# Key-value products of a linear-attention kernel placed in front of the output products, in column tiles of 32

## The chip, the cores and the metric

The kernel runs on one core of a Trainium2 chip. The metric is the device time of one execution in microseconds (us), the median of the runs. Before the change three runs gave a median of 908.3 us (908.1 to 908.41).

## The reference, cut to what matters

A gated linear attention over 4 batches, 8 heads, 768 positions and a head size of 48 feeds two feed-forward layers (384 to 2048 to 384, with a quadratic gate in the first and a leaky gate in the second):

```
for t in range(S):
    state = alpha[:, :, t, :, None] * state + einsum('bhd,bhe->bhde', k[:, :, t], v[:, :, t])
    y[:, :, t] = einsum('bhd,bhde->bhe', q[:, :, t], state)
x = y.transpose(0, 2, 1, 3).reshape(B * S, H * D)
x = gate1(x @ w_in) @ w_out
x = gate2(x @ w2_in) @ w2_out
```

## The kernel before, in words

**Blocks.** The attention is cut into 24 blocks n of 128 positions of one batch (6 chunks by 4 batches, so block n and block n + 4 are neighbours in one batch). Heads go in four pairs g, and each head takes 64 rows, of which 48 are used. For each block TensorE (PE) does four things, all in plain fp32. `turn(n)` (line 638) transposes the scaled keys, `scores(n)` (line 647) multiplies keys and queries, `kv(n)` (line 660) multiplies keys and values into what is added to the state, and `mix(n)` (line 671) makes the output: from block 4 on first the decayed old state times the queries, then the scores times the values. The last four blocks (n from 20) have no `turn` and no `kv`, since nobody reads their state (LAST is 20).

**Tiles of the array.** A product whose stationary operand has 64 columns uses half of the array's 128 columns, and one of 32 columns a quarter; products in different column tiles can run side by side. `kv` uses 8 products with 64 stationary columns, two side by side, and 64 moving columns. In `mix` the first four products of the old state have 64 stationary columns, all that follow have 32, four side by side (a "quad"), with 128 moving columns. The feed-forward products, `turn` and the products of `scores` use all 128 columns (those of `scores` half of the rows).

**Feed-forward.** Two layers of 96 steps G. A step has one `up(G)` (line 594, 18 matmuls of 256 moving columns, weights split into a high and a low part) and, two steps late, one `down(G - 2)` (line 613, 18 matmuls). The loop at line 713 weaves the attention into the first layer, one block per four steps, n = G // 4 + 2: `turn(n)` after `up` where G % 4 is 0, `scores(n)` before `up` where it is 1, `kv(n)` before `up` where it is 2, and `mix(n)` before `up` where it is 3. Blocks 0 and 1 run ahead of the loop (lines 705 to 712). So 18 blocks have their `kv` in the loop (2 to 19), and 20 have the old state in `mix` (4 to 23).

**Other engines.** The order of each engine's work is written out by hand. ScalarE (ACT) computes the gate's first half, the high parts (`x_hi`, `g_hi`, the weights' high parts) and copies the turned keys (`k_step`, line 344). VectorE (DVE) runs the scans of alpha (lines 437 and 450), scales the keys (`kh_step`, line 456), masks the scores (line 464), adds the new key-value product to the state (`add_step`, line 468, three instructions), makes `x_lo` (`x_step`, line 483), and does the gate (`gate_step`, line 499). In the first six steps it also makes the low parts of the first layer's weights (`wi_lo`, line 524), for which `up(2)` to `up(7)` wait. GpSimd (POOL) scales the queries, decays the state and makes `g_lo`; SyncE (SP) issues every DMA. `add_step(n)` waits for `kv_done`; `x_step(n)` waits for ACT's `x_hi`, which waits for the end of `mix(n)`.

Of the kernel before, what the change touches and what calls it, by code (L numbers as in the profile page):

```python
# [5 lines left out]
P = 128  # L6
# [6 lines left out]
PAIRS = H // 2  # L13
# [6 lines left out]
HALF = P // 2  # L20
RUN = P + 1
SPAN = PAIRS * RUN
HEADW = 64
# [15 lines left out]
def build(nc, q, k, v, alpha, w, out):  # L39
    x2_dram = nc.dram_tensor("x2_scratch", (PARTS, P, KD * PT), F32, kind="Internal").ap()  # L40

    with ExitStack() as ctx:
        def sb(name, shape, dt=F32):
            return ctx.enter_context(nc.sbuf_tensor(name, shape, dt))
# [12 lines left out]
        v_in = sb("v_in", [P, 2, H * HEADW])  # L57
# [4 lines left out]
        k_n = sb("k_n", [P, 2, TOK])  # L62
        score = sb("score", [P, 2, 2, TOK])
        state = sb("state", [P, B, PAIRS, STATEW])
        decayed = sb("decayed", [P, 2, PAIRS, STATEW])
# [42 lines left out]
        LAST = BLOCKS - B  # L108

        def q_in(n):  # L110
            return qk_in[:, (n % 2) * 2 * TOK:(n % 2) * 2 * TOK + TOK]
# [7 lines left out]
        def bank(n, j):  # L119
            return acc[:, j, :] if n == 1 else att[:, j, :]  # L120
# [21 lines left out]
        def piece(layer, kind, j):  # L142
            return layer * PIECES + ORDER.index((kind, j))
# [285 lines left out]
        def _(dve):  # L429
            def scan_h(n):  # L430
                dve.wait_ge(alpha_loaded[n % 2], 16 * (n // 2 + 1))
                if n >= 1:
                    dve.wait_ge(kh_ready, n)
                    dve.wait_ge(seed_ready, n)
                if n - 1 >= B:
                    dve.wait_ge(dec_ready, n - B)
                nc.vector.tensor_tensor_scan(h_t[:, 1:SPAN + 1][:, ::-1], a_in[:, n % 2, 1:SPAN + 1][:, ::-1],  # L437
                                             seed_h[:, 1:SPAN + 1][:, ::-1], 0.0, ALU.mult,
                                             ALU.add).then_inc(h_scanned, 1)
                dve.wait_ge(h_scanned, n + 1)  # L440
                if n >= 1:
                    dve.wait_ge(g_scanned, n)
                nc.vector.reciprocal(by_pair(seed_g[:])[:, :, 0], by_pair(h_t[:, 1:SPAN + 1])[:, :, 0]).then_inc(
                    seed_ready, 1)
# [23 lines left out]
            def add_step(n):  # L468
                dve.wait_ge(kv_done, n + 1)
                dve.wait_ge(state_added, 3 * n)  # L470
                if n >= B:
                    dve.wait_ge(dec_ready, n - B + 1)
                old = decayed[:, n % 2] if n >= B else state[:, n % B]
                new = state[:, n % B]
                kv = att[:, 2, 0:PAIRS * HEADW].rearrange("d (g e) -> d g e", g=PAIRS)
                nc.vector.tensor_tensor(new[0:HALF, :, 0:32], kv[0:HALF, :, 0:32], old[0:HALF, :, 0:32],
                                        ALU.add).then_inc(state_added, 1)
                nc.vector.tensor_tensor(new[HALF:P, :, 32:64], kv[HALF:P, :, 0:32], old[HALF:P, :, 32:64],
                                        ALU.add).then_inc(state_added, 1)
                nc.vector.tensor_tensor(new[:, :, 64:96], kv[:, :, 32:64], old[:, :, 64:96],  # L480
                                        ALU.add).then_inc(state_added, 1)
# [17 lines left out]
            def gate_step(G):  # L499
                dve.wait_ge(v_ready, G + 1)  # L500
                nc.vector.tensor_tensor(hid[:, G % 2, :], hid[:, G % 2, :], act_v[:, G % 2, :],  # L501
                                        ALU.max).then_inc(t_ready, 1)
                dve.wait_ge(t_ready, G + 1)
                if G >= 2:
                    dve.wait_ge(g_lo_ready, G - 1)
                nc.vector.scalar_tensor_tensor(g_f[:, G % 2, :], act_v[:, G % 2, :], 1.0, hid[:, G % 2, :],  # L506
                                               ALU.min, ALU.mult).then_inc(g_ready, 1)
# [41 lines left out]
            for G in range(LAYER):  # L549
                n = G // 4 + 2  # L550
                if G % 4 == 0:
                    gate_step(G)
                    if n + 1 < BLOCKS:
                        scan_h(n + 1)
                if G % 4 == 1:
                    if n < BLOCKS:
                        mask_step(n)
                    gate_step(G)
                    if n + 1 < BLOCKS:
                        scan_g(n + 1)  # L560
                if G % 4 == 2:
                    if n < LAST:
                        add_step(n)
                    gate_step(G)
                    if n + 1 < BLOCKS:
                        kh_step(n + 1)
                if G % 4 == 3:
                    if n < BLOCKS:
                        x_step(n)
                    gate_step(G)  # L570
                if G < 6:
                    split_lo(piece(0, WI, G + 2))
                if G > LAYER - STEPS:
                    split_lo(piece(1, WI, G - 1 - (LAYER - STEPS)))
                if G == LAYER - STEPS + 3:
                    x2_step(PARTS)
# [10 lines left out]
            last = (2 * PARTS - 1) % 2  # L587
# [5 lines left out]
        def _(pe):  # L593
# [66 lines left out]
            def kv(n):  # L660
                pe.wait_ge(kn_ready, n + 1)
                pe.wait_ge(v_loaded[n % 2], 16 * (n // 2 + 1))
                for g in range(PAIRS):
                    for hd in range(2):
                        at = (2 * g + hd) * HEADW
                        last = nc.tensor.matmul(bank(n, 2)[hd * HALF:(hd + 1) * HALF, g * HEADW:(g + 1) * HEADW],  # L666
                                                k_n[:, n % 2, at:at + HEADW], v_in[:, n % 2, at:at + HEADW],
                                                start=True, stop=True)
                last.then_inc(kv_done, 1)

            def mix(n):
                pe.wait_ge(masked, 2 * (n + 1))
                pe.wait_ge(v_loaded[n % 2], 16 * (n // 2 + 1))
                opened = set()

                def into(part, k, lhsT, rhs, quads, stop):
                    start = not opened & set(quads)
                    opened.update(quads)
                    return nc.tensor.matmul(bank(n, 0)[part, k * P:(k + 1) * P], lhsT, rhs, start=start, stop=stop,  # L679
                                            skip_group_check=True)  # L680

                if n >= B:
                    pe.wait_ge(dec_ready, n - B + 1)
                    for g in range(PAIRS):
                        at = (g % 2) * HALF
                        into(slice(at, at + HALF), g // 2, decayed[:, n % 2, g, 0:64], q_in(n)[:, g * P:(g + 1) * P],
                             (at // 32, at // 32 + 1), False)
                    for g in range(PAIRS):
                        into(slice(g * 32, (g + 1) * 32), 2, decayed[:, n % 2, g, 64:96],
                             q_in(n)[:, g * P:(g + 1) * P], (g,), False)  # L690
                for k in range(2):
                    for quad in range(4):
                        g, hd = 2 * k + quad // 2, quad % 2
                        at = (2 * g + hd) * HEADW
                        into(slice(quad * 32, (quad + 1) * 32), k, v_in[:, n % 2, at:at + 32],
                             score[:, n % 2, hd, g * P:(g + 1) * P], (quad,), True)
                for hd in range(2):
                    for g in range(PAIRS):
                        at = (2 * g + hd) * HEADW + 32
                        last = into(slice(g * 32, (g + 1) * 32), 2, v_in[:, n % 2, at:at + 32],  # L700
                                    score[:, n % 2, hd, g * P:(g + 1) * P], (g,), hd == 1)
                last.then_inc(y_done, 1)
# [3 lines left out]
            scores(0)  # L706
            turn(1)
            kv(0)
            scores(1)
            mix(0)  # L710
            kv(1)
            mix(1)
            for G in range(2 * LAYER):
                n = G // 4 + 2
                if n < BLOCKS:
                    if G % 4 == 1:
                        scores(n)
                    if G % 4 == 2 and n < LAST:
                        kv(n)
                    if G % 4 == 3:  # L720
                        mix(n)
                up(G)
                if G % 4 == 0 and n < LAST:
                    turn(n)
                if G >= LAG:
                    down(G - LAG)
# [46 lines left out]
```

## Time and profile before

| what | value |
|---|---|
| median of 3 runs | 908.3 us (908.1 to 908.41) |
| the profiled execution, its own time | 908.5 us |
| span of the profiled execution | 906.7 us |
| granted TensorE clock | 0.9 of full speed or more in every one of the page's 40 slices |
| PE busy | 98% |
| DVE, ACT, POOL busy | 47%, 35%, 24% |

The profile is one execution. PE is its matmuls and PEld the weight loads that run beside them. An fp32 product leaves two records on PE (`kv` has 8 products and x16 records), a feed-forward matmul leaves one. A matmul's record is as long as its way through the array (about 0.27 us), so neighbours overlap. What counts for the time is the distance from one start to the next.

### The profile page before, as it was taken

What the parts mean: (1) busy time and instruction counts of PE and PEld (TensorE: products, weight loads), DVE (VectorE), ACT (ScalarE), POOL (GpSimd) and SP (SyncE); (2) the same over time, 40 slices, a digit from 0 to 9 for tenths busy, and PEclk for the clock granted to TensorE, in tenths of its full rate; (3) what the DMA queues carried; (4) which work ended last, traced back from release to release, by engine and by line L of the source; (5) the groups of instructions that cost most, each with busy time, mean ns of one, the idle gap of its engine ahead of it and who ended that gap; (6) DMA issues with size and microseconds to landing.
All of it is one profiled execution on the core that took longest, in us unless ns stands there. A gap on an engine that the chain in (4) does not pass through costs nothing.

```text
span 906.7 us, 20378 instructions
## 1 busy us (share of the span) xinstructions
PE 891.0 (98%) x8784; PEld 868.8 (96%) x8784; DVE 429.1 (47%) x637; ACT 319.8 (35%) x505; POOL 221.6 (24%) x167
## 2 busy tenths in 40 slices
PE   5899999999999999999999999999999999999998
PEld 4799999999999999999999999999999999999998
DVE  6985555555554555555436633333333333323332
ACT  3643233232333332333336633323333333333332
POOL 4783334333333333334325800000000000000000
PEclk9999999999999999999999999999999999999999
DMA  7622121221211121212412401101101100110000
GB/s 244 242 86 76 48 66 58 67 66 56 80 48 66 48 66 59 65 48 65 138 45 87 141 1 36 35 1 36 36 1 36 36 23 15 37 35 1 18 19 18
DMA packets 23994, 53.28 MB, mean 59 GB/s; under 512 B 2656, under 2 KB 3040, under 8 KB 23904
## 3 DMA queue, kind: packets, MB, share of 16 engines
q1 hardware_dynamic: 23904, 51.98, 17.5%
q8 instruction: 69, 1.13, 0.5%
q14 instruction: 21, 0.17, 0.1%
HBM read 42.53 MB, written 9.44 MB: 57 GB/s over the span
## 4 chain that ended last, share of the span: by engine, by line
PE 96%; DVE 2%; issue 1%; ACT 0%; DVEq 0%
PE hid L607 44%; PE acc L627 43%; PE att L679 4%; PE att L656 3%; PE att L666 1%; PE att L643 1%; DVE h_t L437 0%; DVE wi_lo L524 0%; PE acc L656 0%; DVE qk_in L456 0%; DVE hid L501 0%; DVE g_t L450 0%; DVE score L464 0%; PE acc L643 0%; ACT act_v L332 0%
## 5 line engine op out<-in xcount | busy, mean ns | idle before, releaser
L607 PE MATMUL hid<-x_hi,wi_hi 128*128 128x256 f32 x1152 | 325.2, 282 | 4.9 <-DVE wi_lo L524 3.5
L627 PE MATMUL acc<-g_hi,wo_hi 128*128 128x256 f32 x1152 | 319.7, 278 | 0.0
L607 PE MATMUL hid<-x_hi,wi_lo 128*128 128x256 f32 x1152 | 318.6, 277 | 0.0
L607 PE MATMUL hid<-x_lo,wi_hi 128*128 128x256 f32 x1152 | 318.5, 277 | 0.0
L627 PE MATMUL acc<-g_lo,wo_hi 128*128 128x256 f32 x1152 | 318.1, 276 | 0.0
L627 PE MATMUL acc<-g_hi,wo_lo 128*128 128x256 f32 x1152 | 318.0, 276 | 0.0
L607 PEld LDWEIGHTS hid<-x_hi,wi_hi 128*128 128x128 f32 x1152 | 216.2, 188 | 13.6 <-issue 9.8
L627 PEld LDWEIGHTS acc<-g_hi,wo_hi 128*128 128x128 f32 x1152 | 216.3, 188 | 0.2 <-DVE g_lo L518 0.2
L607 PEld LDWEIGHTS hid<-x_lo,wi_hi 128*128 128x128 f32 x1152 | 216.4, 188 | 0.0
L607 PEld LDWEIGHTS hid<-x_hi,wi_lo 128*128 128x128 f32 x1152 | 216.4, 188 | 0.0
L627 PEld LDWEIGHTS acc<-g_lo,wo_hi 128*128 128x128 f32 x1152 | 216.3, 188 | 0.0
L627 PEld LDWEIGHTS acc<-g_hi,wo_lo 128*128 128x128 f32 x1152 | 216.3, 188 | 0.0
L295 POOL TENSOR_TENSOR g_lo<-g_f,g_hi 128x512 fp32r<-128x512 f32 x96 | 136.7, 1424 | 279.6 <-ACT g_hi L342 279.3
L342 ACT ACTIVATE g_hi<-g_f 128x512 fp32r<-128x512 f32 x192 | 121.4, 632 | 190.6 <-DVE g_f L506 126.8
L512 DVE TENSOR_TENSOR g_f<-hid,act_v 128x512 f32<-128x512 f32 x96 | 66.4, 691 | 254.8 <-ACT act_v L335 254.8
L501 DVE TENSOR_TENSOR hid<-hid,act_v 128x512 f32<-128x512 f32 x96 | 67.1, 699 | 168.1 <-ACT act_v L332 168.1
L332 ACT ACTIVATE act_v<-hid,half_bias 128x512 f32<-128x512 f32 x96 | 66.1, 689 | 165.8 <-PE hid L607 165.7
L335 ACT ACTIVATE act_v<-hid 128x512 f32<-128x512 f32 x96 | 57.4, 598 | 188.2 <-PE hid L607 188.2
L506 DVE SCALAR_TENSOR_TENSOR g_f<-act_v,hid 128x512 f32<-128x512 f32 x96 | 66.0, 687 | 3.3
L518 DVE TENSOR_TENSOR g_lo<-g_f,g_hi 128x512 fp32r<-128x512 f32 x96 | 65.4, 681 | 0.1
L301 POOL TENSOR_TENSOR wo_lo<-raw,wo_hi 128x768 fp32r<-128x768 f32 x16 | 32.6, 2035 | 8.2 <-ACT wo_hi L153 8.1
L437 DVE TENSOR_TENSOR_SCAN h_t<-a_in,seed_h 128x516 f32<-128x516 f32 x24 | 33.5, 1396 | 1.7 <-DMA a_in<-alpha_dram 1.6
(68 smaller groups left out, 469.4 us busy)
## 6 DMA issues: line engine op xcount, KB each, us to landing
raw<-w_dram SPq DMA_DIRECT2D x32, 384.0 KB, 4.5
a_in<-alpha_dram SPq DMA_DIRECT2D x24, 258.5 KB, 3.0
qk_in<-k_dram SPq DMA_DIRECT2D x24, 256.0 KB, 2.6
qk_in<-q_dram SPq DMA_DIRECT2D x24, 256.0 KB, 2.7
v_in<-v_dram SPq DMA_DIRECT2D x24, 256.0 KB, 2.9
x_scratch<-o_sb SPq DMA_DIRECT2D x12, 384.0 KB, 3.6
qk_in<-x_scratch SPq DMA_DIRECT2D x12, 384.0 KB, 3.3
out_dram<-o_sb SPq DMA_DIRECT2D x11, 384.0 KB, 2.6
```

The lines of the kernel that those rows point to most:

```text
L295: nc.gpsimd.tensor_tensor(g_lo[:, G % GB, :], g_f[:, G % 2, :], g_hi[:, G % GB, :].bitcast(F32), ALU.subtract).then_inc(g_lo_ready, 1)
L332: nc.scalar.activation(act_v[:, G % 2, :], hid[:, G % 2, :], ACT.Relu, bias=half_bias[:], scale=0.5).then_inc(v_ready, 1)
L335: nc.scalar.activation(act_v[:, G % 2, :], hid[:, G % 2, :], ACT.Copy, scale=0.01).then_inc(v_ready, 1)
L342: nc.scalar.activation(g_hi[:, G % GB, :], g_f[:, G % 2, :], ACT.Copy).then_inc(g_hi_ready, 1)
L437: nc.vector.tensor_tensor_scan(h_t[:, 1:SPAN + 1][:, ::-1], a_in[:, n % 2, 1:SPAN + 1][:, ::-1], seed_h[:, 1:SPAN + 1][:, ::-1], 0.0, ALU. ...
L501: nc.vector.tensor_tensor(hid[:, G % 2, :], hid[:, G % 2, :], act_v[:, G % 2, :], ALU.max).then_inc(t_ready, 1)
L506: nc.vector.scalar_tensor_tensor(g_f[:, G % 2, :], act_v[:, G % 2, :], 1.0, hid[:, G % 2, :], ALU.min, ALU.mult).then_inc(g_ready, 1)
L512: nc.vector.tensor_tensor(g_f[:, G % 2, :], hid[:, G % 2, :], act_v[:, G % 2, :], ALU.max).then_inc(g_ready, 1)
L518: nc.vector.tensor_tensor(g_lo[:, G % GB, :], g_f[:, G % 2, :], g_hi[:, G % GB, :].bitcast(F32), ALU.subtract).then_inc(g_lo_ready, 1)
L607: last = nc.tensor.matmul(hid[:, G % 2, sub * PT:(sub + 1) * PT], wt[:, f, s * P:(s + 1) * P], x[:, part % 2, f, :], start=(f == 0 and n = ...
L627: last = nc.tensor.matmul(acc[:, o, 0:PT], wt[:, 2 * j + sub, o * P:(o + 1) * P], g[:, G % GB, sub * PT:(sub + 1) * PT], start=(j == 0 and ...
L679: return nc.tensor.matmul(bank(n, 0)[part, k * P:(k + 1) * P], lhsT, rhs, start=start, stop=stop, skip_group_check=True)
```

## The change: what it does

In `kv`, each of the 8 products with 64 stationary columns becomes two with 32 (16 products, 32 records, in quads). In `mix`, each of the 4 products with 64 stationary columns becomes two with 32. `kv(n)` moves from the step with G % 4 = 2 to the one with G % 4 = 3, directly in front of `mix(n)`, and on DVE `add_step(n)` moves from before `gate_step` of G % 4 = 2 to before `x_step(n)` of G % 4 = 3. No transfer, buffer or semaphore is added.

```diff
                 if G % 4 == 2:
-                    if n < LAST:
-                        add_step(n)
                     gate_step(G)
                     if n + 1 < BLOCKS:
                         kh_step(n + 1)
                 if G % 4 == 3:
+                    if n < LAST:
+                        add_step(n)
                     if n < BLOCKS:
                         x_step(n)
                     gate_step(G)
...
                 for g in range(PAIRS):
-                    for hd in range(2):
-                        at = (2 * g + hd) * HEADW
-                        last = nc.tensor.matmul(bank(n, 2)[hd * HALF:(hd + 1) * HALF, g * HEADW:(g + 1) * HEADW],
-                                                k_n[:, n % 2, at:at + HEADW], v_in[:, n % 2, at:at + HEADW],
+                    for quad in range(4):
+                        at = (2 * g + quad // 2) * HEADW
+                        rows = at + (quad % 2) * 32
+                        last = nc.tensor.matmul(bank(n, 2)[quad * 32:(quad + 1) * 32, g * HEADW:(g + 1) * HEADW],
+                                                k_n[:, n % 2, rows:rows + 32], v_in[:, n % 2, at:at + HEADW],
                                                 start=True, stop=True)
...
                     pe.wait_ge(dec_ready, n - B + 1)
-                    for g in range(PAIRS):
-                        at = (g % 2) * HALF
-                        into(slice(at, at + HALF), g // 2, decayed[:, n % 2, g, 0:64], q_in(n)[:, g * P:(g + 1) * P],
-                             (at // 32, at // 32 + 1), False)
+                    for k in range(2):
+                        for quad in range(4):
+                            g, hd = 2 * k + quad // 2, quad % 2
+                            into(slice(quad * 32, (quad + 1) * 32), k, decayed[:, n % 2, g, hd * 32:(hd + 1) * 32],
+                                 q_in(n)[:, g * P:(g + 1) * P], (quad,), False)
...
                     if G % 4 == 1:
                         scores(n)
-                    if G % 4 == 2 and n < LAST:
-                        kv(n)
                     if G % 4 == 3:
+                        if n < LAST:
+                            kv(n)
                         mix(n)
                 up(G)
```

## Rows read from the trace of the kernel before

**Rows 1.** The page: its span, and part 1, busy time of each engine.
```profile
span 906.7 us, 20378 instructions
PE 891.0 (98%) x8784; PEld 868.8 (96%) x8784; DVE 429.1 (47%) x637; ACT 319.8 (35%) x505; POOL 221.6 (24%) x167
```

**Rows 2.** Busy time by stretch: stretch, its us, busy us by engine, PEclk, DMA share, GB/s.
```profile
41.00:471.00 430.00, 430.00 (x4656) 411.31 (x4655) 235.09 (x365) 138.79 (x219) 165.13 (x129) 1.00 0.21 67
```

**Rows 3.** Chain that ended last, 250 to 300 us: start us, us, what.
```profile
257.94 2.04 PE acc L627 x18
259.98 0.61 PE att L666 x16
...
262.85 2.04 PE acc L627 x18
264.89 1.82 PE att L679 x48
...
268.97 2.04 PE acc L627 x18
...
273.06 0.44 PE att L643 x4
```

**Rows 4.** Instructions in order of time, PE, around one kv: start us, us, instruction.
```profile
280.66 0.28 PE L627 MATMUL acc<-g_hi,wo_lo 128*128 128x256 f32 x1
280.87 0.69 PE L666 MATMUL att<-v_in,k_n 128*64 128x64 f32 x16
281.48 0.38 PE L607 MATMUL hid<-x_hi,wi_hi 128*128 128x256 f32 x1
281.70 0.28 PE L607 MATMUL hid<-x_lo,wi_hi 128*128 128x256 f32 x1
```

**Rows 5.** The same view, around one mix with the old state (block 14).
```profile
285.78 1.01 PE L679 MATMUL att<-qk_in,decayed 128*64 128x128 f32 x16
286.61 1.06 PE L679 MATMUL att<-score,v_in 128*32 128x128 f32 x32
287.60 0.39 PE L607 MATMUL hid<-x_hi,wi_hi 128*128 128x256 f32 x1
```

**Rows 6.** The same view, around the mix of block 3, without the old state.
```profile
55.81 1.08 PE L679 MATMUL att<-score,v_in 128*32 128x128 f32 x32
56.82 0.39 PE L607 MATMUL hid<-x_hi,wi_hi 128*128 128x256 f32 x1
```

**Rows 7.** The same view at single instants: the records in flight, oldest start first.
```profile
281.03 0.40 PE L666 MATMUL att<-v_in,k_n 128*64 128x64 f32 x8
281.20 0.34 PE L666 MATMUL att<-v_in,k_n 128*64 128x64 f32 x6
...
285.94 0.50 PE L679 MATMUL att<-qk_in,decayed 128*64 128x128 f32 x6
286.05 0.38 PE L679 MATMUL att<-qk_in,decayed 128*64 128x128 f32 x3
...
286.61 0.51 PE L679 MATMUL att<-score,v_in 128*32 128x128 f32 x12
287.05 0.51 PE L679 MATMUL att<-score,v_in 128*32 128x128 f32 x12
...
55.81 0.31 PE L679 MATMUL att<-score,v_in 128*32 128x128 f32 x3
```

**Rows 8.** Groups by line and shape: busy us, mean ns, idle before.
```profile
L666 PE MATMUL att<-v_in,k_n 128*64 128x64 f32 x304 | 13.5, 233 | 0.0
L679 PE MATMUL att<-score,v_in 128*32 128x128 f32 x736 | 25.2, 279 | 0.0
```

**Rows 9.** PE and DVE in order of time, early in the first layer.
```profile
40.78 0.36 PE L607 MATMUL hid<-x_hi,wi_hi 128*128 128x256 f32 x1 [0.90 <-DVE wi_lo L524]
...
35.18 0.28 DVE L476 TENSOR_TENSOR state<-att,state 64x128 f32<-64x128 f32 x1
36.02 0.69 DVE L501 TENSOR_TENSOR hid<-hid,act_v 128x512 f32<-128x512 f32 x1
38.58 2.05 DVE L524 TENSOR_TENSOR wi_lo<-raw,wi_hi 128x768 fp32r<-128x768 f32 x1
```

**Rows 10.** DVE in order of time, in one steady block (block 13).
```profile
264.95 0.68 DVE L456 TENSOR_TENSOR qk_in<-qk_in,h_t 128x512 f32<-128x512 f32 x1
267.29 0.56 DVE L487 TENSOR_TENSOR x_lo<-att,x_hi 128x384 fp32r<-128x384 f32 x1 [1.66 <-ACT x_hi L363]
```

## Prediction

> **What bounds the kernel now.** I read the page first: PE is busy 98% of the span, no other engine more than half [rows 1]. Busy time alone could hide stalls, so the stretches come next: from 41 to 471 us, where the first layer and the attention run, PE is busy 430.00 of 430.00 us at a granted clock of 1.00 [rows 2], which is the upper of its two levels, 2.4 GHz. So from 41 us on a microsecond taken out of PE's stream is a microsecond off the end, as long as no other engine falls behind. The chain that ended last shows what a block costs on PE. A step of `down` and `up` alone lasts 273.06 - 268.97 = 4.09 us. The step with `kv` lasts 262.85 - 257.94 = 4.91, so `kv` costs 0.82. The step with `mix` lasts 268.97 - 262.85 = 6.12, so `mix` costs 2.03 [rows 3]. Together 2.85 us per block; the chain repeats these pieces from block 4 to block 19.
>
> **Where these 2.85 us go.** The single instants give the pace of the products. In `kv` the records in flight move on by three pairs from 281.03 to 281.20, 0.057 us per pair. In `mix` four quads of 32 columns take 287.05 - 286.61 = 0.44, so 0.11 per quad, and a pair of 64 columns takes the same 0.11 (285.94 to 286.05) [rows 7]. So the time of a group goes by its moving columns, whether two halves or four quarters of the array run side by side.
>
> The eight pairs of `kv` need 8 x 0.057 = 0.46 us; 0.36 of its 0.82 is something else. It stands at the ends: the first record of `kv` starts 0.21 after the last of `down`, where neighbours in `down` and `up` start 0.113 apart (2.04 us for 18 [rows 3]). The eight groups and an exit gap fill 0.61 where 0.46 is work, and the next two matmuls of `up` are 0.22 apart instead of 0.11 [rows 4]. That is about 0.10 in front, 0.15 for the first weight load and the way out, and 0.11 behind. `mix` shows the same gaps, and one more inside: its first 16 records and its last 32 take 1.82 us to the start of `up` [rows 5], the 32 alone in block 3 take 1.01 [rows 6]; the 16 are six groups (four pairs, two quads), 0.66 of work, but cost 0.81. The missing 0.15 is the passage from tiles of 64 columns to tiles of 32. From the quads of the state's products to the quads of the scores' no gap is left over: block 3's 32 records cost 8 x 0.11 = 0.88 plus 0.13. So the gap goes with the width of the tile, and each passage costs PE 0.15 to 0.25 us with its ends.
>
> **The change part by part.**
>
> *`kv` and `mix` on PE, blocks 4 to 19.* Afterwards everything between `down` and `up` is one run of quads. `kv` has 32 records in 8 quads of 64 moving columns, `mix` 56 records in 14 quads (the four pairs become four quads, at the same 0.11). The price of a quad with 64 moving columns stands in no row. From below it is 0.053, the 64-column part of 0.11; from above it is the 0.11 of a quad with 128 columns, if the number of records sets the pace. I take 0.057, the pair with the same columns, since with 128 columns pair and quad agree. Sum: 8 x 0.057 = 0.46, 14 x 0.11 = 1.54, one entry gap 0.10, first load and exit 0.13 as in block 3, and 0.11 behind: 2.34 against 2.85, a gain of 0.51. The same by what goes: 0.36 of `kv` and 0.15 inside `mix`. Sixteen blocks: 8.2 us. What is left open here is a gap between `kv` and `mix`, from 0 to 0.15; I take 0, as between the two kinds of quads inside `mix`.
>
> *Block 3* has no old state: 0.36. *Blocks 20 to 23* have no `kv`: 4 x 0.15 = 0.6.
>
> *Block 2* lies in the stretch where `up` waits for VectorE. `up(4)` starts at 40.78 after 0.90 us of idle time that ends with `wi_lo` (38.58, 2.05 long). In front of that `wi_lo`, `add_step(2)` holds VectorE from 35.18 to 36.02 [rows 9]. It moves behind, and `wi_lo` ends some 0.84 earlier. On PE, `kv(2)` has so far run inside an idle stretch and now costs 0.46 before `up(3)`, of which about 0.15 falls into a wait that `up(3)` had. So `up(4)` can start 0.31 later than PE would be free, at about 40.05: gain 0.7 (bounds 0.3 and 0.9).
>
> *Blocks 0 and 1* run ahead of the loop, where PE waits for other engines; I cost them at 0, with 0.2 either way.
>
> *The move of `kv` by one step* takes 0.82 us of cover from the step with G % 4 = 2 and gives the next one 0.31. `down` uses a gate two steps old, so it has a whole step of 4 us in hand. The waits of `kv(n)` (turned keys copied, v loaded) were met a step earlier. Who waits for `kv_done` later than before: ACT's next `k_step` into the same buffer (two blocks on), SP's `load_v` (which also waits for the end of `mix`, and `mix` ends sooner), and `add_step`. The DMAs and their order stay.
>
> *`add_step` on DVE.* It now waits for `kv_done` in front of `x_step` and the gate. Three instructions of 0.28 us [rows 9] take 0.9. `kv` ends 1.5 us before `mix` does, so they run while DVE has so far stood idle: between the key scaling (264.95, 0.68 long) and `x_lo` (267.29) it waits 1.66 us [rows 10]. `x_lo` still follows ACT's `x_hi`, and `up(G + 1)`, which needs it, starts 4 us after `mix`. Cost 0; if that cover were gone, 0.9 us would meet some 2.9 us of slack.
>
> **Sum.** 8.2 + 0.36 + 0.6 + 0.7 = 9.9 us. The profiled execution took 908.5 (1.8 around its span), the median is 0.2 lower; 908.5 - 9.9 = 898.6, less 0.2: 898.4 us.
>
> **Rivals.**
>
> *The number of records sets the pace of short products.* `kv` doubles its records to 32 with half the work in each. No run of small products is faster than 27 ns a record (0.11 for 4 in `mix`, 0.057 for 2 in `kv` [rows 7]), and the counts bear out the shares (x304 and x736 are 19 blocks of 16 and 23 of 32 [rows 8]; the missing ones write to another tile). If 27 ns is a floor, `kv` takes 0.87 instead of 0.46, a block gains 0.10, and the total is 16 x 0.10 - 0.05 + 0.3 + 0.6 = 2.5: 905.8 us. Against it: three records of a quad are in flight in 0.31 us, each about 0.27 long [rows 7], so their starts are at most 0.02 apart. The Trainium skill, page "TensorEngine Tiling (Array Packing)", section "Instruction Overhead", states a rule of this kind: about 60 cycles per matmul, as much for one column as for 60, so that no tiling should come from a dimension that is small already. As an estimate from that page, 60 cycles at 2.4 GHz are 25 ns, `kv` would take 0.80, and the sum would be 3.7 instead of 9.9. The closer starts above speak against taking it as a floor between neighbouring tiles.
>
> *Slower: quads that read the same moving columns don't run side by side.* In every pair and quad so far each member streams its own columns. After the change quads 0 and 1 both stream one head's v, and in the first state products one pair's q. If two such go one after the other, `kv` takes 16 x 0.057 = 0.92 (0.46 more) and the four state quads 0.44 more. A block then loses 0.39 (16 times: 6.2), block 3 loses 0.10, the last four 0.29 each (1.2), block 2 gains 0.24: 915.6 us. It decides from 0.51 us per block on, so when over half of the overlap of these pairs is lost. For it: no row shows two tiles on one stream. Against: pair and quad at 0.11 show that the number of streams costs nothing.
>
> *The gap doesn't go with the tile's width but with the change from one product to another* (new semaphore waits, other operands). Then the passage inside `mix` stays at 0.15, a like one comes between `kv` and `mix`, and a block gains 0.21: 16 x 0.21 + 0.2 + 0.6 = 4.2, 904.2 us. Against it stands the passage from state quads to score quads without a gap, and `turn`, which follows `up` and costs 0.44 for four records of 0.11 [rows 3].
>
> **How the numbers follow.** Forecast 76%, floor per record 12%, gap stays 5%, shared stream 5%; 2% for a wait early in the layer that eats most of the gain. The forecast's own range is 897.2 (quads at 0.053, block 2 at 0.9, a little at the start) to 901 (a gap of 0.15 between `kv` and `mix` in 17 blocks). To hold 8 in 10 it must take in a part of the floor, such as 20 ns per record (0.64 for `kv`, 3.1 us more): 897.0 to 903.0. A measurement of this kernel can tell about 0.2%, 1.8 us, from no change. Faster by more than that: forecast, floor and staying gap, 0.93. Slower: the shared stream, 0.05. The rest, 0.02.
>
> **What would show it.** Right: `kv` with x32 records directly followed by `mix`, first records 0.48 us apart, no gap at the seam; four steps together 0.51 shorter; the step with G % 4 = 2 at 4.09; DVE's `state` adds before `x_lo`, and no new PE wait behind 41 us. Wrong: `kv` longer than 0.6 us, quads of state products over 0.11 each, or PE waiting for `x_lo` or the gate after the moved add.

## The result, and the profile after

The changed kernel takes 898.43 us, the median of 5 runs (896.5 to 899.05), against 908.3 before (5 runs, 908.1 to 908.46). The ratio is 0.9888, 95% interval 0.9874 to 0.9901. The profiled execution of the changed kernel took 898.43 us itself.

Its page, the span and the busy time of each engine, which answer to [rows 1]:

```profile
span 896.6 us, 21338 instructions
PE 881.1 (98%) x9264; PEld 866.3 (97%) x9264; DVE 430.9 (48%) x637; ACT 319.9 (36%) x505; POOL 221.2 (25%) x167
```

PE has 480 records more (8 for each of 20 blocks' state products, 16 for each of 20 `kv`) and is busy 10 us less. PE is still busy for 98% of a span that is 10.1 us shorter. The chain that ended last, which answers to [rows 3] (start us, us, what):

```profile
252.33 2.04 PE acc L627 x18
254.37 2.04 PE hid L607 x18
256.41 2.04 PE acc L627 x18
258.45 0.58 PE att L667 x32
259.04 1.53 PE att L680 x56
260.56 2.25 PE hid L607 x18
262.82 2.04 PE acc L627 x18
...
276.82 2.04 PE acc L627 x18
```

The step that held `kv` is now bare: 256.41 - 252.33 = 4.08 us. The next holds both and lasts 262.82 - 256.41 = 6.41. Before, the two lasted 4.91 + 6.12 = 11.03 [rows 3]; now they last 10.49, so a block gains 0.54 us. The four steps together take 276.82 - 256.41 = 20.41; before they took 20.96.

The seam itself, from the instructions of PE in order of time; the last two lines are single instants, the records in flight, oldest start first. They answer to [rows 4, 5] and [rows 7]:

```profile
278.59 0.28 PE L627 MATMUL acc<-g_hi,wo_lo 128*128 128x256 f32 x1
278.79 0.65 PE L667 MATMUL att<-v_in,k_n 128*32 128x64 f32 x32
279.26 0.84 PE L680 MATMUL att<-qk_in,decayed 128*32 128x128 f32 x24
279.92 1.06 PE L680 MATMUL att<-score,v_in 128*32 128x128 f32 x32
280.91 0.39 PE L607 MATMUL hid<-x_hi,wi_hi 128*128 128x256 f32 x1
281.13 0.28 PE L607 MATMUL hid<-x_lo,wi_hi 128*128 128x256 f32 x1
...
278.87 0.41 PE L667 MATMUL att<-v_in,k_n 128*32 128x64 f32 x16
278.99 0.41 PE L667 MATMUL att<-v_in,k_n 128*32 128x64 f32 x16
```

`kv` lasts 0.47 us from its first record to the first of `mix` (8 quads), the state products 0.66 (6 quads of 0.11), the scores' 0.99 to `up`, as before. Nothing stands at the seams. Two quads of `kv` take 278.99 - 278.87 in these rounded rows; unrounded it is 0.112, so 0.056 each: the pace of the old pairs, with twice the records. What is left of the gaps is one entry (0.20 from the last `down`), one exit, and one wide distance in `up` (0.22).

VectorE in a steady block, which answers to [rows 10]:

```profile
258.51 0.68 DVE L456 TENSOR_TENSOR qk_in<-qk_in,h_t 128x512 f32<-128x512 f32 x1
259.11 0.28 DVE L476 TENSOR_TENSOR state<-att,decayed 64x128 f32<-64x128 f32 x1
...
259.74 0.29 DVE L480 TENSOR_TENSOR state<-att,decayed 128x128 f32<-128x128 f32 x1
261.15 0.56 DVE L487 TENSOR_TENSOR x_lo<-att,x_hi 128x384 fp32r<-128x384 f32 x1 [1.12 <-ACT x_hi L363]
```

The three adds run behind the key scaling, and `x_lo` still waits 1.12 us for ACT. PE shows no wait behind the first 41 us.

### The profile page after: what moved, and what is told of

Same layout as the page of the kernel before. It is cut to its first block, busy times and chain, and to the rows that moved or that the text cites. A ratio compares the mean times of both kernels' runs of the same rounds, so it can differ in the third digit from the quotient of the medians.

```text
span 896.6 us, 21338 instructions
## 1 busy us (share of the span) xinstructions
PE 881.1 (98%) x9264; PEld 866.3 (97%) x9264; DVE 430.9 (48%) x637; ACT 319.9 (36%) x505; POOL 221.2 (25%) x167
## 4 chain that ended last, share of the span: by engine, by line
PE 98%; DVE 1%; issue 0%; ACT 0%; DVEq 0%
PE hid L607 45%; PE acc L627 44%; PE att L680 4%; PE att L656 3%; PE att L667 1%; PE att L643 1%; DVE h_t L437 0%; PE acc L656 0%; DVE wi_lo L524 0%; PE acc L643 0%; DVE hid L501 0%; ACT act_v L332 0%; DVE qk_in L456 0%; DVE x_lo L487 0%; ACT x_hi L363 0%
```

## The experiments

**What do the gaps go with?** Theory W: with a change of tile width. Rival P: with the change from one product to another. Three kernels take the change apart.

*The move alone.* The changed kernel with the old widths:

```diff
-                    for quad in range(4):
+                    for hd in range(2):
...
-                    for k in range(2):
-                        for quad in range(4):
+                    for g in range(PAIRS):
...
```

> The move alone: kv in front of mix, all tile widths as before. Theory W (a gap of PE goes with a change of tile width): kv and the first state products have the same 64 columns, so no gap at their seam; the passage from 64 to 32 inside mix stays. A block with both gains 0.36 us, block 3 about 0.2, the last four blocks nothing; with the start as in the changed kernel about 6.5 us in all, 901.8 us. Rival P (the gap goes with the change from one product to another): a gap of 0.15 at the seam, 0.21 per block, about 904.2 us.

Measured: 901.39 us (899.92 to 902.33), ratio 0.9927 (0.9915 to 0.9939). PE in order of time:

```profile
280.31 0.69 PE L666 MATMUL att<-v_in,k_n 128*64 128x64 f32 x16
280.83 0.96 PE L679 MATMUL att<-qk_in,decayed 128*64 128x128 f32 x16
281.61 1.06 PE L679 MATMUL att<-score,v_in 128*32 128x128 f32 x32
282.60 0.39 PE L607 MATMUL hid<-x_hi,wi_hi 128*128 128x256 f32 x1
```

From `kv` to the state products are 0.52 us, eight pairs (0.46) and 0.05 by which the second pair of `kv` starts late (0.106 behind the first, where later pairs are 0.058 apart; I put it down to the first weight load): no gap at a seam between two products of one width. The state products take 0.78 for 0.66 of work, so the passage from 64 to 32 is still there. W's time was 901.8, P's 904.2. The chain says the same inside one profile:

```profile
259.79 0.61 PE att L666 x16
...
280.38 0.61 PE att L666 x16
```

Four steps take 20.59 us, 0.37 less than the 20.96 before; W foresaw 0.36, P 0.21.

*The widths alone.* The changed kernel with `kv` and `add_step` back in the step before:

```diff
+                    if G % 4 == 2 and n < LAST:
+                        kv(n)
                     if G % 4 == 3:
-                        if n < LAST:
-                            kv(n)
                         mix(n)
```

> The widths alone: everything in 32 columns, kv and add_step where they were. Theory W: the passage inside mix goes in all 20 blocks with the old state (0.15 each, 3.1 us), kv alone keeps its ends and is 0.03 shorter (0.5 us in 17 blocks): 904.7 us. Rival P: the passage inside mix was not one of width, mix stays at 2.03, about 908 us.

Measured: 909.94 us (908.23 to 910.75, 8 runs), ratio 1.0024 (1.0014 to 1.0034): not faster but a little slower, a miss for both. None of the eight runs comes near W's 904.7. Its chain in one block:

```profile
259.90 0.58 PE att L667 x32
260.48 2.32 PE hid L607 x18
262.80 2.12 PE acc L627 x18
264.92 1.67 PE att L680 x56
266.58 2.32 PE hid L607 x18
268.90 2.12 PE acc L627 x18
271.02 2.12 PE hid L607 x18
```

The gaps did what W says: `mix` takes 1.67 instead of 1.82 [rows 3], `kv` 0.58 instead of 0.61. The time went elsewhere. The `up` and `down` from here to `turn` take 2.32 and 2.12 instead of 2.26 and 2.04. That is 0.06 + 0.08 + 0.06 + 0.08 + 0.07 = 0.35 us per block, 5.6 us in 16 blocks, more than the widths gain. Their matmuls start 0.118 us apart, not 0.113. So that narrower tiles by themselves save time is shown for the gaps, not for the kernel. In the last blocks (21 to 23), where the faster pace holds, its four steps take 19.51 us instead of 19.67 before, the 0.16 that W says.

*`kv` alone back in tiles of 64 columns,* still in front of a `mix` of quads:

```diff
-                    for quad in range(4):
-                        at = (2 * g + quad // 2) * HEADW
-                        rows = at + (quad % 2) * 32
+                    for hd in range(2):
+                        at = (2 * g + hd) * HEADW
...
```

> The changed kernel with kv alone back in tiles of 64 columns, still directly in front of mix, whose products all have 32. Order, products and waits are those of the changed kernel, only kv's width differs. Theory W: a passage from 64 to 32 stands at the seam, 0.15 us in each of 17 blocks, 2.6 us: 901.0 us. Rival P: no difference, 898.4 us.

Measured: 904.93 us (899.12 to 905.77, 11 runs), ratio 0.9955 (0.9938 to 0.9973): a median that neither theory foresaw. Three of the eleven runs lie at 899.12, 899.16 and 901.01, the others from 903.29 on; the kernel before ranges from 905.72 to 908.58 beside them. Order, waits and arithmetic are the changed kernel's (8 products of 64 columns do the work of 16 of 32), and the seam has a gap, PE in order of time:

```profile
262.48 0.69 PE L666 MATMUL att<-v_in,k_n 128*64 128x64 f32 x16
263.10 0.86 PE L679 MATMUL att<-qk_in,decayed 128*32 128x128 f32 x24
263.78 1.06 PE L679 MATMUL att<-score,v_in 128*32 128x128 f32 x32
264.76 0.38 PE L607 MATMUL hid<-x_hi,wi_hi 128*128 128x256 f32 x1
```

`kv` needs 0.62 us to the seam instead of 0.47, and the whole piece 2.28 (264.76 - 262.48) instead of 2.12: 0.16 to 0.17 us for one change of width and nothing else. That is close to W's price of 0.15, some 2.8 us in 17 blocks. Most of the rest of the 6.5 us against the changed kernel is again the slower pace, in the chain:

```profile
264.83 2.32 PE hid L607 x18
267.15 2.12 PE acc L627 x18
269.27 2.12 PE hid L607 x18
```

against 2.25, 2.04 and 2.05: 0.22 us per block, some 3.5 us. The same kernel went once more to see whether this pace belongs to the passage.

> The kernel with kv in 64 columns in front of mix once more. In its first profile up and down between mix and turn ran at 0.118 us per matmul in 16 blocks, not at 0.113, and its runs lay between 899 and 906 us. Theory S (which pace holds differs between executions of one kernel, and the passage costs 0.17 us per block apart from it): either the slow pace again and 904 to 906 us, or 0.113 and about 901 us, kv with mix and up 0.17 us longer than in the changed kernel at the same pace. Rival (the slow pace is the price of the passage in this place): the slow pace again in every run, none under 903 us.

Measured: 901.16 us; four of the six runs lie between 900.63 and 901.17, two at 904.76 and 905.67. The profiled execution took 905.67, with the same 2.32 and 2.12. So one kernel has executions on both sides, and these four lie at W's 901.0. That they ran at 0.113 is inferred from their times, since none of them was profiled. What decides the pace stays open.

**The half clock at `up(2)`.** The start of the changed kernel held something that no step foresaw: `up(2)` took 3.89 us. Its line of the chain, PE's wait in front of it (us in total, times, longest), and busy time in two stretches (stretch, its us, busy us by engine, PEclk, DMA share, GB/s):

```profile
28.81 3.89 PE hid L607 x18
...
PE hid L607 <- DVE wi_lo L524: 3.2, 1, 3.2
...
27.00:30.00 3.00, 1.19 (x6) 1.22 (x7) 3.00 (x5) 0.91 (x2) 3.00 (x2) 0.84 0.17 49
30.00:33.00 3.00, 3.00 (x18) 3.00 (x17) 2.96 (x4) 0.89 (x2) 1.43 (x2) 0.59 0.91 334
```

From 30 to 33 us PE did 18 records at a granted clock of 0.59, a stretch mostly at the lower of the two levels, 1.2 GHz. PE had stood still up to 28.81, waiting 3.2 us for `wi_lo`; `kv(2)`, which used to lie in that wait, had left it. My theory was that the move had made the clock fall.

```diff
+                    if G == 2:
+                        kv(n)
                     if G % 4 == 3:
-                        if n < LAST:
+                        if 2 < n < LAST:
                             kv(n)
```

> The changed kernel, but kv of block 2 alone goes back in front of up(2), into the stretch where PE waits for wi_lo. Theory C (in the changed kernel PE stands still from 25.6 to 28.8 us because kv(2) has left this stretch, the granted clock falls to half, and up(2) takes 3.89 us): up(2) takes 2.2 us at a clock of 1.00; up(4) then waits for wi_lo until 39.7 instead of starting at 40.5, so 0.8 us of the 1.7 arrive at the end: 897.6 us. Rival N (the clock falls there for another reason): up(2) stays at 3.9, 898.4 us or a little more.

Measured: 898.57 us (898.01 to 898.92), ratio 0.9899 (0.9886 to 0.9911). The clock falls all the same, with the wait for `wi_lo` down to 2.6 us:

```profile
30.00:33.00 3.00, 3.00 (x18) 3.00 (x17) 2.96 (x5) 0.77 (x2) 1.43 (x2) 0.56 0.84 296
```

Theory C fell. Two repetitions and one other order of VectorE's work followed.

> The kernel before, unchanged, for a second profile. Theory D (when the clock first rises, and whether it falls at up(2), differs from execution to execution and is no work of the change): the clock first rises at another time than 17.8 us, and this profile may show the fall that the first one lacks; four steps of the steady layer still take 20.96 us. Rival: the fall belongs to the changed order, and the kernel before never shows it.

Measured: 907.67 us (905.94 to 908.52, 11 runs), ratio to itself 0.9999 (0.9991 to 1.0008). The kernel before falls to half clock as well, in the same two stretches:

```profile
27.00:30.00 3.00, 0.82 (x7) 0.85 (x8) 2.97 (x5) 1.22 (x2) 3.00 (x2) 0.99 0.13 51
30.00:33.00 3.00, 3.00 (x16) 3.00 (x16) 2.96 (x5) 0.88 (x2) 1.42 (x2) 0.50 0.97 327
```

Of its chain, the first and the fifth `up`:

```profile
19.90 2.30 PE hid L607 x18
...
40.49 2.05 PE hid L607 x18
```

Its wait for `wi_lo` is 2.5 us here and 2.6 in the first profile, where the clock stayed up. The four steady steps take 20.96 again. So the fall comes to the same kernel in one execution and not in another, and is no price of the change alone.

> The changed kernel, unchanged, for a second profile. Theory D: the steady layer again takes 20.42 us for four steps, the start (up to up(3)) moves by up to 2 us. Rival: the same start to 0.1 us.

Measured: 897.84 us (897.61 to 898.06), ratio 0.989 (0.9875 to 0.9904). The layer is the same, the start is 0.2 to 0.4 us earlier, and the clock falls again. The same two lines of its chain:

```profile
19.23 2.31 PE hid L607 x18
...
40.30 2.12 PE hid L607 x18
```

Last, VectorE makes `wi_lo` directly behind the gate:

```diff
                 if G % 4 == 0:
                     gate_step(G)
+                    early_lo(G)
                     if n + 1 < BLOCKS:
                         scan_h(n + 1)
...
-                if G < 6:
-                    split_lo(piece(0, WI, G + 2))
```

(`early_lo` is the removed line; it stands behind `gate_step` in the other three steps, too.)

> The changed kernel with one order on DVE altered: in the first six steps wi_lo comes directly behind the gate, before the scans and the key scaling. Theory C2 (the granted clock falls because PE has stood still before up(2)): the stand-still of 3.2 us before up(2) shrinks to about 0.5 us, the clock stays at 1.00, up(2) takes 2.2 us instead of 3.9, and up(4) starts at 38 to 39 us instead of 40.5: about 896.5 us. Rival N2 (the clock falls a fixed time after it first rose, whatever PE does): up(2) or its neighbours still run at half clock for 3.4 us, about 898 us.

Measured: 896.5 us (894.46 to 896.79), ratio 0.9871 (0.9858 to 0.9884). The two stretches:

```profile
27.00:30.00 3.00, 3.00 (x28) 3.00 (x28) 2.97 (x5) 0.85 (x1) 3.00 (x2) 1.00 0.90 305
30.00:33.00 3.00, 2.96 (x77) 2.59 (x76) 2.97 (x5) 1.63 (x3) 1.18 (x2) 1.00 0.26 99
```

And of the list of waits, PE's for `wi_lo` (us in total, times, longest):

```profile
PE hid L613 <- DVE wi_lo L524: 1.0, 1, 1.0
```

The wait shrinks from 3.2 to 1.0 us, the clock stays at 1.00, and the time is 1.3 us under that of the changed kernel beside it on the same chip (897.84), with no run in common, so this order beats both kernels. Not all of the start's gain arrives: the first matmul of `up(4)` starts at 36.79 us instead of 40.14 in the changed kernel's second profile, but `turn(3)` then waits 0.8 us for VectorE and some steps run at 0.118 us per matmul, and at `up(8)` 1.9 us are left (58.22 against 60.12). That the clock stays up speaks for C2 and against N2, in one profile; the last section sets all ten side by side.

## Why the prediction was right, and where it was not

The forecast was 898.4 us from a gain of 9.9; measured are 898.43 and, in the later comparison, a gain of 907.82 - 897.84 = 10.0.

*Blocks 4 to 19* (8.2 forecast): right, and a little low. Four steps take 20.41 instead of 20.96, 16 x 0.55 = 8.8. The work after was foreseen at 2.34 us and is 6.41 - 4.08 = 2.33. The rest of the 0.04 per block comes mostly from the bare step, which I read as 4.09 from rounded rows and which is 4.08, so `kv` and `mix` had cost 2.87 before.

*The quad with 64 moving columns* (0.057 taken, 0.053 to 0.11 as bounds): 0.056, and no gap to `mix`.

*Block 3 and blocks 20 to 23* (0.36 and 0.6): right; the trace gives 0.38 for the two steps of block 3, and 5.96 instead of 6.12 for the `mix` step of each of the last four, 0.64.

*Block 2* (0.7, bounds 0.3 and 0.9): wrong in sign. The step that failed is "`up(4)` can start 0.31 later than PE would be free, at about 40.05", a gain over a wait for `wi_lo`. In the two profiles with the fallen clock, from `up(0)` to `up(4)` are 40.49 - 19.90 = 20.59 us before and 40.30 - 19.23 = 21.07 after: a loss of 0.48. With `up(2)` at half clock PE is late by itself and no longer waits for `wi_lo`, so the earlier `wi_lo` buys nothing. What is left is 0.43 for `kv(2)` on PE's path and 0.14 because `up(3)` and the `down` behind it run at 0.118 us per matmul in the changed kernel; 0.08 less goes to `up(2)` and its `down`. I had taken the one profiled start for the rule. Whether the term holds when the clock stays up is not shown: the changed kernel has no profile of that kind.

*Blocks 0 and 1* (0, with 0.2 either way): the spread was too small. `up(0)` starts at 19.90 and 20.49 before, at 19.23 and 19.46 after. But the kernel with only `kv(2)` put back, whose code is the same up to there, starts it at 20.09, and the move alone, with the old widths, at 19.39. Over the ten profiles this start goes with the moment at which the granted clock first rose, whatever the kernel: from 18.85 for a rise at 14.15 us to 20.49 for one at 17.78. So most of it is the execution's. In these profiles it hides block 2's loss.

*The sum* owes its agreement to 0.1 us partly to luck. Blocks 3 to 23 were forecast at 9.2 us and gave 0.4 + 8.8 + 0.6 = 9.8. The start was forecast at 0.7 and gave 0.2 to 0.3 (the first matmul of `up(4)` starts at 40.78 and 40.33 us before, at 40.50 and 40.14 after; a line of the chain is dated from the end of the matmul before it, 0.16 later). Two misses cancel.

*`add_step` on VectorE* (0): right. `x_lo` waits for ACT, not for the adds.

*The rivals.* The floor per record fell: 32 records in 0.47 us are under 15 ns each, where the old rows allowed 27. The rule of the Trainium skill's page "TensorEngine Tiling (Array Packing)", section "Instruction Overhead" (about 60 cycles per matmul, so 25 ns by the estimate above), does not hold here if it is counted per record: `kv` would take 0.80 us, and the measurement decides. Counted per product (16 in 0.47 us, 29 ns each) it is not contradicted. The shared moving columns fell: quads that read the same v or q keep 0.056 and 0.11. That the gap goes with the product fell by the seams: none between equal widths, about 0.16 between unequal ones at the same seam.

## What to carry to other kernels

When PE is the bound, look at the distance between matmul starts around each group of small products, not at their durations: here a change of tile width cost 0.1 to 0.2 us, and two groups next to each other in one width pay the ends once. (Within a run of column tiles, only the change from 64 columns to 32 was measured, not the way back.) Four tiles of 32 columns kept the pace of two of 64 (0.056 and 0.11 us per group), so the width could be chosen to agree with the neighbour. But measure the whole kernel: the move alone gained 6.5 us, the widths alone lost 2, and both together gained 9.9. What is moved out of a stall costs its full price at its new place, and a term that rests on one execution's start deserves a wide bound.

## What was not expected

The granted clock fell to its lower level at `up(2)` after a stand-still of 2.5 us in one profile of the kernel before, and did not after one of 2.6 in the other. In the changed kernel it fell in both profiles (3.1 and 3.2 us), it also fell after 2.6 in two other kernels (the widths alone, and `kv(2)` put back), and with a stand-still of 1.0 it stayed up. Half clock costs `up(2)` 1.5 us there (from its first matmul to the first of the next `down`, 3.73 us in the changed kernel against 2.20 in the first profile of the kernel before).

When the clock rose matters as well. The changed kernel's clock first rose at 15.40 us from the span's start; the stretches from there on:

```profile
15.41:29.05 13.64, 8.74 (x154) 8.01 (x150) 11.67 (x14) 7.73 (x14) 7.04 (x5) 1.00 0.69 232
29.06:32.45 3.39, 3.39 (x18) 3.39 (x18) 3.35 (x6) 0.80 (x2) 1.82 (x2) 0.50 0.78 276
```

By the clock that the traces record, eight of the ten profiles have the fall, and in all eight it came 13.65 us after the first rise, which lay between 14.15 and 16.73. The two without it differ from them in one thing each. In the first profile of the kernel before, the clock rose last of all (17.78 us), and 13.65 us later PE had been back at work for 1.6 us. With `wi_lo` first it rose at 15.23, as in the others, but PE had stood still for only 1.0 us. So neither the time since the rise nor the length of the stand-still decides alone; two profiles without a fall are too few to say more.

The matmuls of `up` and `down` have two paces at a granted clock of 1.00, 0.113 and 0.118 us. Behind small products the slower one can hold to the next `turn`. It appeared in all of blocks 4 to 19 in three profiles (the widths alone, and twice `kv` in 64 columns) and in none of these blocks in the other seven, and can cost 5.6 us. Blocks 2 and 3 need not go with the rest: behind the `mix` of block 3 the changed kernel and the kernel before have the slower pace in both profiles, and those three have the faster one there. No run here tells what selects it.
